# Re-ordering the preparation of one decay piece in the first chunk of a complex linear recurrence

**Trace summary.** How to read it: one execution, slowest core, us unless ns; L and a number is a source line. 1 busy time by engine, 2 the same in 40 slices (tenths; PEclk the granted TensorE clock), 3 DMA queues, 4 the chain that set the end, 5 groups by cost and what they waited for, 6 DMA issues and landing times.

```text
span 1056.2 us, 15696 instructions
## 1 busy us (share of the span) xinstructions
PE 936.4 (89%) x6064; PEld 889.9 (84%) x6064; DVE 580.7 (55%) x969; ACT 375.9 (36%) x525; POOL 134.6 (13%) x152
## 2 busy tenths in 40 slices
PE   2688999999702999999999999999999999999995
PEld 0567878888602999999999999999999999999995
DVE  6967777654322766666656454545444454535442
ACT  7977888845301444444433211111100111111110
POOL 7214231322062000000000001010000101010101
PEclk9888999999955999999999999999999999999998
DMA  9987643220065567667456201010100000000000
GB/s 172 166 128 135 91 80 70 38 54 1 2 209 187 165 195 204 199 199 208 154 163 187 78 1 46 1 46 1 34 12 23 23 24 23 23 23 1 23 1 22
DMA packets 209596, 90.04 MB, mean 85 GB/s; under 512 B 151909, under 2 KB 205541, under 8 KB 209514
## 3 DMA queue, kind: packets, MB, share of 16 engines
q1 hardware_dynamic: 197258, 66.13, 26.8%
q10 hardware_dynamic: 9040, 12.78, 3.7%
q0 software_dynamic: 3216, 10.05, 2.6%
HBM read 73.51 MB, written 15.39 MB: 84 GB/s over the span
## 4 chain that ended last, share of the span: by engine, by line
PE 78%; ACT 7%; issue 5%; DVE 4%; POOL 2%; SPq 1%; DMA 1%; ACTq 0%; DVEq 0%; POOLq 0%
PE psum L1555 26%; PE psum L1567 14%; PE psum L1509 9%; PE psum L1522 9%; PE psum L1394 4%; PE psum L1403 3%; PE psum L1384 2%; PE psum L1439 2%; POOL xs_scratch L464 2%; PE psum L1420 2%; PE psum L1373 1%; PE psum L1442 1%; SPq L496 1%; PE psum L1375 1%; PE psum L1496 1%
## 5 line engine op out<-in xcount | busy, mean ns | idle before, releaser
L1555 PE MATMUL psum<-xT_parts,w_parts 128*128 128x384 f32 x1728 | 316.5, 335 | 1.8 <-DVE xT_parts L1053 1.8
L1555 PEld LDWEIGHTS psum<-xT_parts,w_parts 128*128 128x128 f32 x1728 | 302.4, 189 | 2.1 <-issue 2.1
L1061 DVE TENSOR_TENSOR group_work<-group_work,psum 128x384 f32<-128x384 f32 x96 | 53.2, 554 | 235.1 <-ACT group_work L1352 235.1
L1352 ACT ACTIVATE group_work<-psum 128x384 f32<-128x384 f32 x96 | 47.1, 491 | 355.4 <-PE psum L1555 355.4
L1567 PE MATMUL psum<-w_parts,act_parts 128*128 128x384 f32 x864 | 166.3, 335 | 5.7 <-DVE act_parts L1069 5.7
L1567 PEld LDWEIGHTS psum<-w_parts,act_parts 128*128 128x128 f32 x864 | 150.8, 188 | 8.4 <-DVE act_parts L1069 8.4
L1509 PE MATMUL psum<-xT_parts,expert_parts 128*128 128x384 f32 x648 | 129.6, 344 | 6.4 <-DVE expert_parts L1007 4.3
L1522 PE MATMUL psum<-act_parts,expert_parts 128*128 128x384 f32 x648 | 124.1, 335 | 1.4 <-DVE act_parts L1012 1.4
L1509 PEld LDWEIGHTS psum<-xT_parts,expert_parts 128*128 128x128 f32 x648 | 114.0, 191 | 9.0 <-DVE expert_parts L1007 6.5
L1522 PEld LDWEIGHTS psum<-act_parts,expert_parts 128*128 128x128 f32 x648 | 112.9, 188 | 2.7 <-DVE act_parts L1012 2.4
L1007 DVE TENSOR_TENSOR expert_parts<-group_work,expert_parts 128x768 fp32r<-128x768 f32 x74 | 70.7, 957 | 62.5 <-ACT expert_parts L1283 61.7
(11 more groups left out here) (156 smaller groups left out, 1029.2 us busy)
## 6 DMA issues: line engine op xcount, KB each, us to landing
group_work<-in_w SPq DMA_DIRECT2D x160, 192.0 KB
group_work<-xs_scratch SPq DMA_DIRECT2D x11, 579.0 KB, 4.4
yT_scratch<-group_work ACTq DMA_DIRECT2D x9, 576.0 KB, 4.9
arena<-in_q SPq DMA_DIRECT2D x24, 192.0 KB, 3.7
arena<-in_k SPq DMA_DIRECT2D x24, 192.0 KB, 3.7
arena<-in_v SPq DMA_DIRECT2D x24, 192.0 KB, 3.7
group_work<-yT_scratch SPq DMA_DIRECT2D x7, 576.0 KB, 3.8
arena<-in_a_re SPq DMA_DIRECT2D x12, 192.0 KB, 3.8
```

The lines of the kernel that those rows point to most:

```text
L1061: link(nc.vector.tensor_tensor(sig[:, w % 2, :], sig[:, w % 2, :], psum[:, w % 2, 0:GW], ALU.mult))
L1352: nc.scalar.activation(sig[:, w % 2, :], psum[:, w % 2, 0:GW], ACT.Sigmoid).then_inc(s_sig, 1)
L1555: last = nc.tensor.matmul(psum[:, b, 0:GW], wt[:, i, k, f * P:(f + 1) * P], x_p[:, j, g % 2, k, :], start=(k == n == 0), stop=(k == KC - 1 ...
```

**Starting point.**

| | before |
|---|---|
| time, median of 3 (lowest to highest) | 1056.63 us (1056.45 to 1057.9) |
| the profiled execution: its time, its span | 1057.9 us, 1056.2 us |
| PE busy | 936.4 us (89%) |
| DVE busy | 580.7 us (55%) |
| ACT busy | 375.9 us (36%) |
| POOL busy | 134.6 us (13%) |
| PE busy from 45 to 60 us, granted clock | 11.28 of 15 us, 0.57 |
| PE busy from 60 to 75 us, granted clock | 14.16 of 15 us, 0.98 |
| PE busy from 75 to 90 us, granted clock | 9.80 of 15 us, 0.70 |
| PE busy from 90 to 130 us, granted clock | 37.57 of 40 us, 0.98 |

**Reference program.**

```python
def _attn_ref(q, k, v, a_re, a_im):            # 4 batches, 8 heads, 768 steps, head width 48
    mag = np.sqrt(a_re * a_re + a_im * a_im)
    scale = np.minimum(mag, 0.999) / (mag + 1e-06)
    a_re_n, a_im_n = (a_re * scale, a_im * scale)
...
    for t in range(S):
        new_re = ar * S_re - ai * S_im
        new_im = ar * S_im + ai * S_re
        S_re, S_im = (new_re + kv, new_im)
        y[:, :, t] = np.einsum('bhd,bhde->bhe', q[:, :, t], S_re)
...
def reference(**kwargs):
    attn_out = _attn_ref(**attn_kwargs)
    x = attn_out.transpose(0, 2, 1, 3).reshape(B * S, H * D)
    x = _moe_ref(x=x, **moe_kwargs)       # 8 experts, one for each token
    return _moe2_ref(x=x, **moe2_kwargs)  # silu(x @ w_gate) * (x @ w_val) @ w_out
```

**Change tried.** In the units 2 to 9 steps of the pieces 2, 3 and 4 are put in other places of VectorE's and ScalarE's programs, and in the first chunk GpSimd no longer waits for a rotation ahead of its decays of the even units. No instruction is added or removed but that wait.

```diff
@@ GpSimd
                 if u in CUMULATE:
-                    if u % 2 == 0:
+                    if m >= 1 and u % 2 == 0:
                         pool.wait_ge(c_prod, u // 2 + 2)
                     decay(CUMULATE[u])
@@ VectorE
                 if u == 0:
                     mag2(2)
+                if u == 2 * B:
+                    ln_a(EARLY)
                 if prepared and at == 2:
                     highest_im(prepared)
...
                 if u == 2:
                     add_carry(1)
-                    highest_im(2)
-                    lowest_re(EARLY)
                 if u == 3:
                     ln_a(2)
-                if u == 5:
+                    highest_im(2)
+                if u == 4:
+                    lowest_re(EARLY)
+                if u == 6:
                     mag2(EARLY)
-                if u == 6:
+                if u == 7:
                     ratio(EARLY)
                 if u == 2 * B:
                     add_carry(2)
...
                 if u == 7:
-                    ln_a(EARLY)
                     rotate(B)
-                if u == 2 * B:
                     highest_im(EARLY)
@@ ScalarE
                 if u % 2 == 0 and 0 <= done < NT:
                     take_yT(done)
-                if u == 2 * B:
-                    angle(EARLY)
-                    rows(done)
                 if u < UNITS:
                     evacuate(u)
-                if u % 2 == 0 and 0 <= done < NT and u != 2 * B:
+                if u % 2 == 0 and 0 <= done < NT:
                     rows(done)
...
                 if u == 4:
                     square_re(EARLY)
+                if u == 5:
                     square_im(EARLY)
-                if u == 5:
                     inverse_re(EARLY)
                 if u == 6:
                     ln_mag2(EARLY)
                     inverse_mag(EARLY)
+                if u == 7:
                     correction(EARLY)
                 if u == 2 * B:
+                    angle(EARLY)
                     trig(1, 1)
                 if 1 <= m < NCH - 1 and at == 0:
                     ln_exp_tables()
                 if prepared:
-                    if at == (1 if m == 1 else 0):
+                    if at == 0:
                         ln_re(prepared)
                     if at == 1:
                         square_re(prepared)
-                    if at == (2 if m == 1 else 1):
                         square_im(prepared)
```

**Effect.** Slower: a run takes 0.69% more time than it did.

| | before | after |
|---|---|---|
| time, median (lowest to highest) | 1056.63 us (1053.05 to 1060.28) | 1063.86 us (1059.81 to 1067.58) |
| ratio, 95% interval | | 1.0069 [1.0053, 1.0087] |
| span of the profiled execution | 1056.2 us | 1061.8 us |
| TensorE, ScalarE, VectorE busy | 936.4, 375.9, 580.7 us | 935.1, 375.7, 581.1 us |

The changed kernel is slower by 7.2 us (0.7%). No engine is busy for more than 1 us longer; the time is waiting, and TensorE at its lower clock. In the changed kernel's lines ScalarE's numbers are one higher and TensorE's one lower than before (L1158 is L1159, L1384 is L1383).

The account below looks back on a forecast made before the run. The prediction took single-step hand-overs among TensorE, ScalarE and VectorE in the first 100 us as the bound: 3.6 + 3.1 + 1.4 = 8.1 us, less 1, about +7 on 1056.63, so 1063.6 us, range 1059.0 to 1067.0.

Parts of the forecast that it names:

- The late sum, and the maximum ahead of the state addition: Piece 3's squares' sum one unit later, then the maximum over im (1.73 us) before the state addition at 81.93: 3.6 us.
- the turn of the next chunk: ScalarE around the decays of tile 7: idle for the sum, im squared pushed into unit 5, ending about 2.6 us later.
- the step to the rotation: VectorE, rotation of tile 4: the capped logarithm of piece 3 stood ahead, so some 1.8 of 2.6 us reach it.
- ScalarE's pieces behind the copy of unit 8: Angle (1.47 us) and row copy (about 0.4) after the transposes, a logarithm (1.4) ahead of the next copy: 3.1 us.
- The second square of piece 4: ScalarE: this square now runs ahead of the decays of tile 8, before the router matmul at 96.33: 1.4 us.
- 1 us given back by TensorE's own waits: 1 us taken off the 8.1 us sum for small waits that TensorE had anyway.
- its earlier decays gain nothing and may slow a rotation: GpSimd's earlier decays gain nothing on the path and may slow a rotation by sharing with VectorE; no size given.
- The other side: Capped logarithm (2.8 us) leaves the rotation's front, late ScalarE pieces fill waits, tile 4 transposed 2 us sooner: 1054.5 us; faster 0.09.

Follow-up runs that it names:

- the filled pair: All changed but ScalarE's order of units 8 to 10, against the kernel before, both with TensorE's waits filled by unused transposes: 1055.32 and 1051.59 us.

**Why the prediction was right, and where its terms were off.**

**Direction, size and cause.** The forecast was 7 us slower by re-ordering alone, and 7.2 us were measured (1063.86 against 1056.63 us, ratio 1.0069 [1.0053, 1.0087]). The main cause is ScalarE's new order in units 8 to 10, which puts a row copy, an angle and a logarithm ahead of a copy that TensorE waits for: with it alone on the kernel before, the kernel took 1062.3 us (+5.4), and with everything changed but that, 1058.3 us (+1.4). The rest is, by the traces, the preparation of piece 3, whose sum of squares stands one unit later on VectorE, and two maxima that now stand ahead of state additions. These numbers include what TensorE's clock does. By order alone, read where the clock was full, ScalarE's order of units 8 to 10 costs 3.4 us and the rest of the change 3.7 us. Without filling, the trace with that rest alone had less of the lower clock than the one before (a granted clock of 0.77 and 0.89 in the stretches from 45 to 60 and 75 to 90 us, against 0.57 and 0.70). That fits the 1.4 us that were left of its 3.7; with one trace each, it is not shown for the medians.

**The late sum, and the maximum ahead of the state addition: 3.6 us forecast, 2.7 us measured.** The prediction had ScalarE idle until the sum was there, and it did: 3.07 us, where it had begun the logarithm without any such wait. To see what this costs at full clock, TensorE's waits were filled with unused transposes in both orders. With this part changed and ScalarE's later order left alone, ScalarE began the logarithm 4.0 us later, the decays of tile 6 came 2.5 us later, those of tile 7 1.8 us and the state addition 2.8 us (81.58 against 78.80 us), of which 0.1 us stood already at the copy of unit 5. The mechanism was right. The mis-sized step was the 2.6 us taken for the turn of the next chunk, which came 1.8 us late. ScalarE had 1.9 us of slack ahead of the decays of tile 7, and the correction moved into it; with the whole of the slack used, the 2.5 us of tile 6 had shrunk to 1.8. The prediction's own figures (71.4 us for the end of the sum, 67.11 for the logarithm's start, 1.96 us of slack) give 4.3 - 1.96 = 2.3 us, and it doesn't say what makes them 2.6. From there the step to the rotation was right: it took 0.8 us off, and the rotation came 1.1 us late, 0.7 us less than the turn.

**ScalarE's pieces behind the copy of unit 8: 3.1 us forecast, 3.14 us measured.** The row copy and the angle had run while ScalarE waited 5.60 us for TensorE, and the logarithm after the copy that TensorE waited for. Put between two such copies they cost their durations. With this order alone the copy of unit 9 lost 3.14 us to that of unit 8, without filling and with it.

**The second square of piece 4: 1.4 us forecast, 0.2 us measured.** This step was wrong. The square came into unit 9, but the logarithm had left unit 9 for unit 8 in the same change, and the sum had already charged it there. ScalarE has two pieces of that length in unit 9 before and after; the copy of unit 10 lost only 0.22 us to that of unit 9. One move was counted twice.

**1 us given back by TensorE's own waits: nothing measured.** From unit 11 to unit 47 the shift is +5.58 us to within 0.01 us.

**A part that the sum left out: 1.0 us.** The maximum over im of piece 2 also moved ahead of a state addition, in unit 3. With the clock full in both traces, the copy of unit 5 came 7.31 us after that of unit 4 in the changed order and 6.34 us in the order before, and TensorE waited 1.13 us for that addition. At the lower clock it nearly vanishes: without filling, at a clock of 0.77 in both, the same stretch took 8.21 and 8.07 us. The maximum was not moved by itself.

**The clock, which the sum left out too.** In the changed kernel's profile the wait of 3.06 us at 95 to 98 us is followed by a mean granted clock of 0.63 from 98 to 110 us, that is, most of it at the lower of the two levels, 1.2 in place of 2.4 GHz; this cost 3.8 us, and 4.2 us with ScalarE's part alone. But the order before has such stretches too (0.70 from 75 to 90 us), and with all these waits filled the orders still lie 7.6 us apart, 1051.6 and 1059.2 us. So the lower clock explains much of where the loss shows in a trace and little of its size.

**What was luck.** By order, at full clock, the parts make 1.0 + 2.7 + 3.1 + 0.2 = 7.0 us, next to the forecast of 7. The forecast came there with 0.9 us too much for the late sum, 1.2 us too much for the square, 1 us taken off that was not given back, and 1.0 us left out. That these cancel is luck, as it is that the lower clock costs both orders about the same (filling gave 5.3 us back in the kernel before and 4.7 us in the changed one). The 0.6 us between 7.0 and the 7.6 us of the filled kernels fits the stretch in which the filled changed kernel ran its transposes at 1.97 in place of 1.09 us, 1.3 us at the copy of unit 8 in one trace; it was not tried by itself.

**From run to run.** Two traces of programs that are the same up to the copy of unit 8 differ by 2.55 us between the copies of units 4 and 5: 10.62 us at a granted clock of 0.57 from 45 to 60 us, and 8.07 us at 0.77. The Trainium skill, page "TensorE: Matmul & The Clock Gate", section "What's actually happening", says that the default state is the throttled one, that activity releases it, and that the number of slow matmuls differs from run to run for one kernel. These traces agree. With the waits filled, five times of the order before lay between 1051.2 and 1052.6 us, and nine without filling between 1053.1 and 1060.3 us.

**GpSimd.** The forecast was that its earlier decays gain nothing and may slow a rotation. In the changed kernel the two multiplications of one rotation took 3.44 us beside GpSimd's decays, and 1.82 us before, when GpSimd waited for them. The page "GPSIMD Engine Reference" of the Trainium skill, section "Key points", says that GpSimd shares its SBUF interfaces with VectorE and contends with VectorE instructions that have two SBUF inputs; that is what a rotation has. No milestone moved by it as far as the traces show (the copy of unit 6 was 0.3 us later in the filled pair, and the square of im stands there as well), and the wait was not tried alone.

**The other side.** The strongest case for a faster kernel was that the rotation of tile 4 would no longer stand behind the capped logarithm and would gain 2 us, if ScalarE's late pieces fell into waits. The rotation did become free of the capped logarithm, which had held it 0.8 us, but ScalarE's turn, on which it also waits, came 1.8 us later.

**What to carry to other kernels.**

In a pipeline whose engines run in program order, work that stands in an engine's wait is free, and the same work behind that wait costs its full length: before moving a step, look for the row that waits for this engine next. When several steps move between units, write down for each unit what it held before and after, or one of them is counted twice and another left out. Where TensorE waits for a few microseconds in a chain of short hand-overs, try unused matmuls in a free bank, as many as fit in the wait at the lower clock; here 50 transposes made the kernel before 5.3 us faster, and 18 at the lower clock, in a kernel with ScalarE's part of the change, held the next matmuls up by 2.9 us. To tell order from clock, compare two traces only over stretches in which both have the same granted clock.

**What the runs showed of the hardware that was not expected.**

Unused transposes in three waits took 0.5% off the kernel before (1051.6 against 1056.9 us), and its five times spread over 1.5 us, where 22 without them spread over 7.3; ten times of the changed kernel with filling still spread over 2.9 us. The waits ahead of a stretch at the lower clock could be short: with ScalarE's order in units 8 to 10 changed alone, TensorE waited 2.91 us ahead of eight transposes and 1.69 us behind them, and then ran some 9 us at a granted clock of 0.50, in which eight score matmuls took 1.96 us in place of 1.06. The same transposes cost 2.84 us for 24 at the full clock and 4.05 us for 18 at the lower one, so each one cost 0.23 us in place of 0.12.
